# Strassen's algorithm for the first products of a feed-forward pass, two steps at a time

**Profile.** The page is one execution under the profiler, slowest core; times in us unless marked ns, Lnnn a source line. Parts: engine busy times, 40 slices in busy tenths (PEclk is TensorE's granted clock), DMA queues, the critical chain, the costliest instruction groups (busy, mean ns, idle before and its releaser), DMA issues.

```text
span 878.8 us, 15318 instructions
## 1 busy us (share of the span) xinstructions
PE 873.3 (99%) x5851; PEld 726.0 (83%) x5851; DVE 479.9 (55%) x823; ACT 315.7 (36%) x544; POOL 139.5 (16%) x181
## 2 busy tenths in 40 slices
PE   9999999999999999999999999999999999999998
PEld 7888888888888888888888888888888888888897
DVE  8898688767676666554455443342442433433423
ACT  6743333333323333332445443233332233233222
POOL 2253344322442232331000000000000000000000
PEclk9999999999999999999999999999999999999999
DMA  8656335433262432211122000200200200200201
GB/s 264 196 143 163 95 95 131 107 83 90 80 154 60 104 93 58 59 50 47 62 99 82 1 0 1 37 1 1 36 0 0 36 0 0 36 0 0 37 0 37
DMA packets 94177, 55.74 MB, mean 63 GB/s; under 512 B 67920, under 2 KB 84656, under 8 KB 94128
## 3 DMA queue, kind: packets, MB, share of 16 engines
q1 hardware_dynamic: 94128, 55.06, 24.4%
HBM read 46.13 MB, written 8.91 MB: 63 GB/s over the span
## 4 chain that ended last, share of the span: by engine, by line
PE 94%; DMA 2%; DVE 1%; SPq 1%; issue 1%; ACT 0%; ACTq 0%
PE bank L1022 15%; PE bank L1023 14%; PE bank L1024 14%; PE bank L1048 13%; PE bank L1049 13%; PE bank L1052 13%; PE bank L1120 2%; PE bank L1101 2%; PE bank L1131 1%; PE bank L1064 1%; PE bank L1062 1%; PE bank L1063 1%; DMA unit_in<-rkv_tm 1%; PE bank L1109 1%; DMA x<-w 1%
## 5 line engine op out<-in xcount | busy, mean ns | idle before, releaser
L1022 PE MATMUL bank<-x_hi,w_hi 128*128 128x512 f32 (+1 forms) x570 | 223.6, 392 | 0.1
L1024 PE MATMUL bank<-x_hi,w_lo 128*128 128x512 f32 (+1 forms) x570 | 222.0, 390 | 0.0
L1023 PE MATMUL bank<-x_lo,w_hi 128*128 128x512 f32 (+1 forms) x570 | 222.0, 389 | 0.0
L566 ACT CAST g_hi<-g 128x512 fp32r<-128x512 f32 x192 | 119.3, 621 | 284.1 <-PE bank L1052 221.9
L1048 PE MATMUL bank<-g_hi,w_hi 128*128 128x512 f32 x528 | 206.0, 390 | 0.0
L1052 PE MATMUL bank<-g_hi,w_lo 128*128 128x512 f32 x528 | 205.4, 389 | 0.0
L1049 PE MATMUL bank<-g_lo,w_hi 128*128 128x512 f32 x528 | 205.4, 389 | 0.0
L767 DVE TENSOR_TENSOR g<-g,bank 128x512 f32<-128x512 f32 x96 | 65.9, 687 | 226.0 <-ACT g L560 226.0
L774 DVE TENSOR_TENSOR g_lo<-g,g_hi 128x512 fp32r<-128x512 f32 x192 | 141.9, 739 | 3.7 <-ACT g_hi L566 3.7
L1022 PEld LDWEIGHTS bank<-x_hi,w_hi 128*128 128x128 f32 x570 | 107.0, 188 | 23.1 <-issue 0.3
L1024 PEld LDWEIGHTS bank<-x_hi,w_lo 128*128 128x128 f32 x570 | 107.0, 188 | 22.3
(11 more groups left out here) (139 smaller groups left out, 666.8 us busy)
## 6 DMA issues: line engine op xcount, KB each, us to landing
unit_in<-rk_fm SPq DMA_DIRECT2D x21, 448.0 KB, 4.5
unit_in<-w SPq DMA_DIRECT2D x9, 768.0 KB, 4.4
unit_in<-rkv_tm SPq DMA_DIRECT2D x20, 288.0 KB, 4.5
unit_in<-rkv_tm SPq DMA_DIRECT2D x40, 144.0 KB, 4.4
x<-w SPq DMA_DIRECT2D x7, 768.0 KB, 7.6
unit_in<-w_fm SPq DMA_DIRECT2D x22, 226.2 KB, 4.3
passing<-tmp SPq DMA_DIRECT2D x16, 256.0 KB, 2.0
keys_tok<-passing SPq DMA_DIRECT2D x64, 64.0 KB, 2.6
```

Source lines behind the costliest of these rows:

```text
L566: nc.scalar.copy(g_hi[:, p, :], g[:, p, :]).then_inc(ghi_done, 1)
L1022: nc.tensor.matmul(h_ps[j % 2][:, :], wh, xh, start=k == 0, stop=False)
L1023: nc.tensor.matmul(h_ps[j % 2][:, :], wh, xl, start=False, stop=False)
L1024: last = nc.tensor.matmul(h_ps[j % 2][:, :], wl, xh, start=False, stop=k == KT - 1)
```

**Old kernel.**

| What | Value |
|---|---|
| Median of three executions | 880.49 us (lowest 879.84, highest 2254.69) |
| Profiled execution, first to last instruction (its span) | 878.8 us |
| PE (matmuls) busy | 873.3 us, 99% |
| PE weight loads busy | 726.0 us, 83% |
| DVE busy | 479.9 us, 55% |
| ACT busy | 315.7 us, 36% |
| POOL busy | 139.5 us, 16%, none after the middle of the span |
| Granted TensorE clock | 1.000 |

**Task.**

```python
x = attn_out.transpose(0, 2, 1, 3).reshape(3072, 384)
h = x @ w_in            # first pass: 384 -> 2048
x = (h * clip(h + 3, 0, 6) / 6) @ w_out
h = x @ w_in2           # second pass
out = (h * sigmoid(h)) @ w_out2
```

**Change tried.** The second pass takes two steps (t = 0, 1) and two hidden tiles together, a group; there are 3 x 8 = 24 groups, all written out without a loop. A group's first products are a 2 x 2 block product for each of the three 128-wide blocks of the width, 12 block products before. Strassen's algorithm with shared sums replaces the eight of two blocks by seven, with four left for the third: 11 block products, 33 matmuls for 36. The four sums of the second product stay at 9 matmuls each.

Around it: GpSimd forms mixed weights and mixed inputs, and the low parts of all inputs; ScalarE copies the first product out of PSUM; VectorE makes five additions a group; the gate of three of four tiles then works from SBUF. The three sums of each of two steps sit in six banks. The first pass's results go to DRAM and come back, to make room for the mixed operands: ScalarE starts the store of step 4 in slot 2 of the first pass's last step (slots are hidden tiles), the first weight chunk is loaded over its place, and ScalarE rounds the first mixed inputs in slots 4 and 5. All outputs now leave transposed, in four strided stores for each 128-wide block, the last group's sums ordered so that the first of its two steps is complete ahead of the second.

```diff
-STAGE1, STAGE2 = 2, 3
+STAGE1, STAGE2 = 2, 2
+SLOT = KT * NT
+SUPER, GROUPS = STEPS // 2, FT // 2
+FIRST_GATED = FT * STEPS
+P1, C11, P6, P7, P5, C21, C12 = range(1, 8)
...
+        LAST_WHI_SLOTS = {7: 0, 9: 1, 11: 2, 13: 3}
+        GROUP_WHI = {1: (4,), 2: (5, 6), 4: (7,)}
+        LAST_X_SLOTS = {4: FIRST_ORDER[0:3], 5: FIRST_ORDER[3:7]}
...
+                elif i == CHUNKS:
+                    sp.wait_ge(x2_kept_out, 16 * (STEPS - 1))
+                elif i == CHUNKS + 1:
+                    sp.wait_ge(x_low, 3)
...
+            def store_blocks(c):
+                to = out[c:c + 1].rearrange("o (x j) b d -> (o j) b x d", j=Q)
+                for m in range(KT):
+                    sp.wait_ge(turned_out, KT * c + m + 1)
+                    for a in range(P // Q):
+                        sp.dma_start(to[:, :, :, m * P + a * Q:m * P + a * Q + Q],
+                                     out_blocks[c % 2][a * Q:a * Q + Q, m, :].rearrange("j (b x i) -> j b x i", b=B, i=Q)).then_inc(stored, 16)
...
+            def weights_mixed(k):
+                raw = raw_view(CHUNKS + 2 * k).rearrange("p (r j i n) -> p r j i n", r=2, j=2, i=KT)
+                to = mixed_w[k % 2].rearrange("p (r x n) -> p r x n", r=2, x=3)
+                pool.wait_ge(*raw_landed(CHUNKS + 2 * k))
+                if k >= 2:
+                    pool.wait_ge(mixed_wlo_done, k - 1)
+                nc.gpsimd.tensor_tensor(to[:, :, 0, :], raw[:, :, 1, 0, :], raw[:, :, 1, 1, :], ALU.add).then_inc(w_mixed, 1)
+                pool.wait_ge(w_mixed, 4 * k + 1)
+                nc.gpsimd.tensor_tensor(to[:, :, 1, :], to[:, :, 0, :], raw[:, :, 0, 0, :], ALU.subtract).then_inc(w_mixed, 1)
+                nc.gpsimd.tensor_tensor(raw[:, :, 1, 0, :], raw[:, :, 0, 0, :], raw[:, :, 1, 0, :], ALU.subtract).then_inc(w_mixed, 1)
+                pool.wait_ge(w_mixed, 4 * k + 2)
+                nc.gpsimd.tensor_tensor(to[:, :, 2, :], raw[:, :, 0, 1, :], to[:, :, 1, :], ALU.subtract).then_inc(w_mixed, 1)
+
+            def x2_mixed(s):
+                x1b = x2_slot(3, 0)
+                pool.wait_ge(x2_back, 32 * (s + 1))
+                if s > 0:
+                    pool.wait_ge(stored, 16 * (1 + 2 * KT * STORES * (s - 1)))
+                nc.gpsimd.tensor_tensor(x_raw(s, X1D), x1b, x_raw(s, X1A), ALU.subtract).then_inc(x_mixed, 1)
+                pool.wait_ge(x_mixed, 5 * s + 1)
+                nc.gpsimd.tensor_tensor(x_raw(s, X2M), x_raw(s, X2B), x_raw(s, X1D), ALU.subtract).then_inc(x_mixed, 1)
+                nc.gpsimd.tensor_tensor(x1b, x_raw(s, X2B), x1b, ALU.subtract).then_inc(x_mixed, 1)
+                pool.wait_ge(x_mixed, 5 * s + 2)
+                nc.gpsimd.tensor_tensor(x_raw(s, X2N), x_raw(s, X2A), x_raw(s, X2M), ALU.subtract).then_inc(x_mixed, 1)
+                nc.gpsimd.tensor_tensor(x_raw(s, X3D), x_raw(s, X3A), x_raw(s, X3B), ALU.subtract).then_inc(x_mixed, 1)
+
+            def x2_low(s, o):
+                pool.wait_ge(x_high, x_place(s, o))
+                high = x_operand(x_hi, mixed_x_hi, o)
+                nc.gpsimd.tensor_tensor(x_operand(x_lo, mixed_x_lo, o), x_raw(s, o), high.bitcast(f32), ALU.subtract).then_inc(x_low, 1)
+
+            weights_mixed(0)
+            x2_mixed(0)
+            for o in FIRST_ORDER[0:7]:
+                x2_low(0, o)
+            weights_mixed(1)
+            for o in LATE_X:
+                x2_low(0, o)
+            weights_mixed(2)
+            weights_mixed(3)
+            for s in range(1, SUPER):
+                if s == 1:
+                    pool.wait_ge(mixed_wlo_done, CHUNKS // 2)
+                x2_mixed(s)
+                for o in LATER_ORDER:
+                    x2_low(s, o)
...
+            def keep_x2(c):
                 act.wait_ge(sums_a, 2 * c + 4)
                 act.wait_ge(sums_v, c + 2)
-                for k in range(KT):
-                    nc.scalar.copy(x_half(x_hi, c, k), x2_step(c, k)).then_inc(x2hi_done, 1)
-
-            def x_half(part, c, k):
-                return part[:, bass.ds((c % 2) * (KT * NT) + k * NT, NT)]
+                if some(c):
+                    act.wait_ge(x2_kept_out, 16 * c)
+                nc.scalar.dma_start(x2_saved[bass.ds(c, 1)].rearrange("o p n -> (o p) n"), x2_kept(c)).then_inc(x2_kept_out, 16)
+
+            def x2_high(s, o):
+                if s == 0:
+                    act.wait_ge(x2_back, 32)
+                    act.wait_ge(x_mixed, 5)
+                    act.wait_ge(hidden_full, FT * (STEPS if o in LATE_X else STEPS - 1))
+                else:
+                    act.wait_ge(x_mixed, 5 * (s + 1))
+                    act.wait_ge(product_full, PRODUCTS * (GROUPS * s - 1) + FREE_BEHIND[o])
+                nc.scalar.copy(x_operand(x_hi, mixed_x_hi, o), x_raw(s, o)).then_inc(x_high, 1)
...
+            for j in range(2, FT - 1):
                 tile(FT * c + j, j, ACT.Relu)
...
+                if j == 2:
+                    keep_x2(c - 1)
+                for o in LAST_X_SLOTS.get(j, ()):
+                    x2_high(0, o)
+                if j in LAST_WHI_SLOTS:
+                    second_whi(CHUNKS + LAST_WHI_SLOTS[j])
+            gate(FT * c + FT - 1, 1, ACT.Relu)
+
+            def swish(G, i):
+                n = gated_no(G, i)
+                if i == 0:
+                    act.wait_ge(product_full, PRODUCTS * G + C11)
+                else:
+                    act.wait_ge(mix_done, MIXES * G + (MIX22, MIX21, MIX12)[i - 1])
+                act.wait_ge(glo_done, n - 1)
+                nc.scalar.activation(g[:, i % 2, :], h_ps[0][:, :] if i == 0 else h_sb[i % 2], ACT.Sigmoid).then_inc(gate_done, 1)
+
+            def group(G):
+                s, q = G // GROUPS, G % GROUPS
+                chunks = GROUP_WHI.get(q, ()) if s == 0 else ()
+                filled = FILLED_BEHIND if q == GROUPS - 1 and s < SUPER - 1 else {}
+                act.wait_ge(product_full, PRODUCTS * G + P1)
+                nc.scalar.copy(kept_p1, h_ps[0][:, :]).then_inc(p1_kept, 1)
+                if G == 0:
+                    for o in LATE_X:
+                        x2_high(0, o)
+                for i in chunks[0:1]:
+                    second_whi(CHUNKS + i)
+                ghi(gated_no(G, 0) - 1, 1)
+                for o in filled.get(0, ()):
+                    x2_high(s + 1, o)
+                swish(G, 0)
+                for o in filled.get(1, ()):
+                    x2_high(s + 1, o)
+                ghi(gated_no(G, 0), 0)
+                for i in chunks[1:]:
+                    second_whi(CHUNKS + i)
+                for o in filled.get(2, ()):
+                    x2_high(s + 1, o)
+                swish(G, 1)
+                ghi(gated_no(G, 1), 1)
+                if G == 0:
+                    sums_out(STEPS - 1)
+                for o in filled.get(3, ()):
+                    x2_high(s + 1, o)
+                swish(G, 2)
+                swish(G, 3)
+                if G == 0:
+                    keep_x2(STEPS - 1)
+                for o in filled.get(4, ()):
+                    x2_high(s + 1, o)
+                if G < SUPER * GROUPS - 1:
+                    ghi(gated_no(G, 2), 0)
...
+            def added_up(G, part, other, into):
+                in_bank = {U2: P6, U3: P7, MIX22: P5, MIX21: C21, MIX12: C12}[part]
+                dve.wait_ge(product_full, PRODUCTS * G + in_bank)
+                nc.vector.tensor_tensor(into, other, h_ps[0 if part in (MIX22, MIX12) else 1][:, :], ALU.add).then_inc(mix_done, 1)
+
+            def gated_mixed(G, i):
+                dve.wait_ge(gate_done, gated_no(G, i) + 1)
+                nc.vector.tensor_tensor(g[:, i % 2, :], g[:, i % 2, :], h_sb[i % 2], ALU.mult).then_inc(g_done, 1)
+
+            def turn_out(s, t):
+                if s < SUPER - 1:
+                    dve.wait_ge(summed, gated_no(GROUPS * s + GROUPS - 1, 2 + t) + 1)
+                    dve.wait_ge(x_low, OPERANDS * (s + 2))
+                else:
+                    dve.wait_ge(stored, 16 * (1 + 2 * KT * STORES * s))
                 for m in range(KT):
-                    nc.vector.transpose(out_blocks[:, m, :], acc[m][:, :]).then_inc(turned_out, 1)
...
+                    if s == SUPER - 1:
+                        dve.wait_ge(block_summed, KT * t + m + 1)
+                    nc.vector.transpose(out_blocks[t][:, m, :], acc2[t][m][:, :]).then_inc(turned_out, 1)
+
+            def group(G):
+                s, q = G // GROUPS, G % GROUPS
+                chunks = GROUP_WHI.get(q, ()) if s == 0 else ()
+                evicted = s - 1 if q == 0 and s > 0 else None
+                glo(gated_no(G, 0) - 1, 1)
+                dve.wait_ge(p1_kept, G + 1)
+                added_up(G, U2, kept_p1, u2)
+                gated(gated_no(G, 0), 0, None, None)
+                if evicted is not None:
+                    turn_out(evicted, 0)
+                for i in chunks[0:1]:
+                    second_wlo(CHUNKS + i)
+                glo(gated_no(G, 0), 0)
```

(221 more changed lines are left out.)

187 lines of the change are left out of this document (110 added, 77 removed).

**Estimate beforehand.** The prediction took TensorE to bound the second pass. It summed -17.1 us for matmuls, +1 for the groups, +6 for the entry and +1 for the end to -9, so 871.5 us, range 864 to 880.

**Effect.** New time over old: 1.0075, so slower.

The changed kernel takes 886.70 us (median of four executions, 886.02 to 886.91) against 880.49 us before (four too): ratio 1.0075, 95% interval 1.006 to 1.009. The ratio is worked out over the undisturbed executions, without the one of 2254.69 us, and differs a little from that of the two medians (1.0071). The kernel is slower by 6 us, where 871.5 was forecast with a range up to 880. The profiled execution took 886.02 us, 884.3 us of it from first to last instruction.

A forecast was written before the change was run, and what follows sets the result against it.

The forecast's parts named there:

- the end: Behind the last matmul: 3.0 us before, to grow by about 1 us for a transpose and four strided stores.
- the entry: First pass's last step: ScalarE waits in slot 4 for GpSimd's first mixed input, so TensorE stands still about 6 us.
- the groups: Second pass's 24 groups: most run without a stall, additions hidden behind other products or sums; 1 us allowed for all.
- The saved matmuls: Second pass: 3 fewer matmuls in each of 24 groups, 16.2 us; with 0.9 us from the last step, -17.1 us.
- the last step's form: Last step: 192 matmuls at about 0.174 us traded for 144 at 0.2256 us, another 0.9 us saved.
- the fear that VectorE's additions come late in every group: Second pass, strongest way to slower: 0.8 us of stall in each of 24 groups, giving 891 us.

**Why the prediction was wrong.**

The kernel came out 6.2 us slower (886.7 for 880.5 us; ratio 1.0075, 1.006 to 1.009), where 9 us faster was forecast. **The main cause is the end of the kernel:** behind the last matmul the changed kernel runs on for 14.1 us, before 3.0 us. Both of the last two steps now leave in strided stores, 24 of 64 KB. One queue issues them 0.67 us apart, so 16 us pass from the first issue at 866.3 to the end of the last at 882.4. With the last two steps in six stores of 256 KB instead, the same bytes in another arrangement, the kernel took 876.0 us, 10.7 us less. Of the 15.2 us between forecast and measured time, the end makes 10, the entry 2.5 and the groups 2.

**The end, predicted at +1 us: this is the step that failed.** The prediction added "a transpose and four strided stores of 2.2 us each", as if only the last block's stores came behind the last matmul. It took the time to landing for the price and forgot the rate: how often one queue can start a store. The profile before could have told it. There the queue issued twelve such stores for each step but the last, 0.60 us of the queue each, and had a whole step of some 65 us for them; only the last step used another form, four stores of 192 KB. The source line's query on the kernel before (shortest, median and longest in ns, first and last start in us):

```profile
L433 SPq DMA_DIRECT2D out<-tmp x60: 597/598/1282, 553.3 to 823.5; - x60
```

The term measured +11.1 us, 10 more than given. Splitting the stores between two queues alone gave 880.3 us, 6.4 less. Halving the issue took 7.6 us off; about 1 us came back, as a store then took up to 3.4 us to land for 2.2, with the DMA engines at 0.9 or more where one queue had kept them at 0.56. By estimate 24 small stores need about 9 us of these engines. The Trainium skill, "DMA: Bandwidth & Descriptors" (section "Issuing engines are not separate DMA queues"), says that more issuing engines only save the time to start a DMA, which is usually small relative to the DMA. The mechanism agrees, the "usually small" does not hold here: issue was 0.67 us a store against about 0.37 us of the DMA engines, and saving it was worth 6.4 us. The same page asks for pieces of at least 512 bytes for full rate (section "Specifications"); the stores of 2 KB pieces in this case agree, landing 256 KB in the time that 64 KB took in 128-byte pieces (2.1 and 2.2 us).

**The entry, predicted at +6 us: right mechanism, a little too small.** The chain named (store of step 4, chunk load over it, weights mixed, inputs mixed, ScalarE waiting in order) is what the trace shows. The inputs were mixed at 442.6 for 445 forecast. The stand-still was nevertheless longer, 6.8 us for 6, because TensorE stopped at 439.6 and not at 442: the sums of hidden tile 4 need their low part, and VectorE makes it behind the product of tile 5, which waited for ScalarE's gate of that tile (444.2 for 436.1 before). To that come 1.65 us, which eight matmuls at a lower clock took more than at the old pace; the prediction had no term for it. With GpSimd mixing the inputs before the weights, and nothing else changed, the kernel took 877.5 us, 9.2 less, with TensorE busy throughout.

**The saved matmuls, predicted at -17.1 us (72 matmuls, 16.2, and the last step's form, 0.9): right.** With each group's first product done twice, 72 matmuls more, the kernel took 16.35 us longer, 0.227 us a matmul. So the groups run at TensorE's pace, and the fear that VectorE's additions come late in every group was rightly given a small chance: no two matmuls of the groups started more than 0.3 us apart, until two gaps of 0.51 and 0.34 us in the very last sums. The interval was read as 0.2256 us from a count that takes in overlapping matmuls; 0.2267 us was right, which changes this term by 0.1 us.

**What was left at +1 us for the groups is about +3 us, and of another kind.** The interval between matmuls grew from 0.2267 to 0.2284 us over 1683 matmuls, 2.9 us. With every product of seven groups in eight reading the same two operand blocks it fell to 0.2272 and the time by 1.7 us; so it lies mainly with the operands. Whether their places or their values matter stays open, and so does the small rest.

The sum by what was measured: -16.3 for the matmuls, -0.8 for the last step's form (144 x 0.2267 for 192 x 0.1742), +2.9 for the interval, +8.5 for the entry, +11.1 for the end. That makes +5.4; the profiled spans differ by 5.5.

With both repairs, GpSimd's order and the stores from two queues, the kernel took 871.0 us, ratio 0.9896 (0.9879 to 0.9912), faster than the changed kernel and the one before. That this is within 0.5 us of the forecast is chance: there the entry costs nothing where 6 us were forecast, the end costs 4.7 us more than before where 1 was, and the groups 3 where 1 was. With the last block also turned by TensorE and stored at once it took 870.3 us, ratio 0.9887 (0.9872 to 0.9902), which the intervals don't tell from 871.0.

**What to carry to other kernels.**

When work is taken from the engine that sets the pace, look at the two seams, where the new arrangement is entered and where it ends: here the saving of 17 us came in full and both seams together took back 20. At the end, count what is issued behind the first finished result, at the rate of one queue and not at the time to landing of one transfer. Where engines work in order, put what has its data first: a swap of two calls was worth 9 us.

**What the runs showed of the hardware.**

- A 64 KB store in 128-byte pieces took 0.63 us of the queue that issued it (0.67 us from start to start). Two queues together issued one every 0.34 us and then kept the DMA engines 0.9 busy or more.
- The queue's time for a store went with its pieces more than with its bytes: 0.34 us for 256 KB in 128 pieces of 2 KB, 0.64 us for 256 KB in 512 pieces of 512 bytes (one store), 0.63 us for 64 KB in 512 pieces of 128 bytes.
- After 6.8 us without a matmul TensorE ran eight matmuls at about 0.43 us, the first 0.59, before it returned to 0.2267. The granted clock of those 4 us was 0.53 in the mean, close to the lower of its two levels (1.2 GHz for 2.4); it had fallen while TensorE was idle, and was back at 1.00 in the 10 us behind (columns: stretch, length, busy us of PE, PEld, DVE, ACT and POOL, granted clock, DMA share, GB/s):

```profile
440.00:446.00 6.00, 0.00 (x0) 0.00 (x0) 1.05 (x2) 2.57 (x5) 5.23 (x6) 0.74 0.00 0
446.00:450.00 4.00, 3.54 (x9) 2.82 (x10) 1.42 (x3) 2.95 (x6) 4.00 (x4) 0.53 0.32 84
450.00:460.00 10.00, 10.00 (x46) 8.26 (x45) 5.31 (x7) 4.83 (x7) 2.96 (x3) 1.00 0.19 61
```

- Matmuls of the same shape didn't all follow at the same interval: 0.2267 us in the pass before, 0.2284 us in the mean of the groups, 0.235 us from hi x hi to the next matmul where a mixed input meets a plain weight.
